# Start-up of a fused attention and two-layer MoE kernel: transposes of batch 0 reordered, weight blocks split in pairs

### What does this kernel compute?

```python
# attention, per batch and head: pooled (by 4) attention plus a band of +-3 tokens
q_d, k_d, v_d = (t.reshape(B, H, S // 4, 4, D).mean(axis=3) for t in (q, k, v))
out_up = np.repeat(softmax(scale * q_d @ k_d.T) @ v_d, 4, axis=2)
out_local = softmax(np.where(abs(i - j) < 4, scale * q @ k.T, -1e9)) @ v
x = (out_up + out_local)           # [2304, 512]
# first layer pair, d_ff 2048
r = np.maximum(x @ w_in, 0.0)
x = (s * (r * r) + b) @ w_out
# second layer pair, d_ff 1536
out = ((x @ w_a) * (x @ w_b)) @ w2
```

### Which lines change?

Seven things are altered, all in the boot or chunk 0, except that the order of the two transposes and of their evictions is swapped in every unit.

- A boot unit's pooled probabilities are transposed in the same tick as the local ones, behind them, and ScalarE evicts both before it goes on to the exponentials of the next unit.
- In the boot, q is transposed into bank 2 and k into banks 6 and 7 (before: both into 6), with the waits that this needs.
- ScalarE evicts q one boot tick earlier.
- Blocks split in the boot: three, at boot ticks 21, 26 and 32; before two, at ticks 17 and 22.
- The other blocks are split in pairs: high parts at the end of every even slot, low parts in the middle of the odd slot behind it, ahead of the squaring.
- Blocks are loaded in pairs in odd slots, and block 5 ahead of the slots.
- On ScalarE's DMA queue the second head's k goes ahead of the identity matrix.

```diff
-BOOT_BLOCK_TICKS = (-17, -12)
+BOOT_BLOCK_TICKS = (-13, -8, -2)
+        def turn_q_bank(u):
+            return 2 if alone(u) else 0
             load_q(5)
+            load_block1(5)
             for slot in range(SLOTS):
                 c, f = divmod(slot, F1)
-                if c == 0 and f + 5 < F1:
-                    load_block1(f + 5)
+                if c == 0 and f % 2 == 1:
+                    for block in range(f + 5, min(f + 7, F1)):
+                        load_block1(block)
...
             # turn_k
                 if alone(u):
                     past(pe, k_taken, m)
-                    past(pe, q_taken, u)
             # turn_q
-                if leads(u):
+                if alone(u):
+                    past(pe, q_taken, u)
+                elif leads(u):
                     pe.wait_ge(k_taken, pair(u) + 1)
...
-                    mm = nc.tensor.transpose(bank[:, turn_bank(u), w * WQ:(w + 1) * WQ],
+                    mm = nc.tensor.transpose(bank[:, turn_q_bank(u), w * WQ:(w + 1) * WQ],
             # scores
                     if u >= 2:
-                        pe.wait_ge(q_taken, PAIRS)
+                        pe.wait_ge(k_taken, PAIRS)
             # turn_local
-                if alone(u):
-                    past(pe, ptl_taken, u)
+                if u == 0:
+                    pe.wait_ge(q_taken, PAIRS)
+                elif alone(u):
+                    pe.wait_ge(ptl_taken, u)
             # TensorE's order
-                for u in at_tick(g, 11, 6):
-                    turn_pooled(u)
                 for u in at_tick(g, 10, 6):
                     turn_local(u)
+                for u in at_tick(g, 10, 6):
+                    turn_pooled(u)
             # ScalarE's order
-                for u in at_tick(g, 12, 6):
-                    take_pooled(u)
                 for u in at_tick(g, 11, 6):
                     take_local(u)
+                for u in at_tick(g, 11, 6):
+                    take_pooled(u)
...
-                for u in at_tick(g, 2, -4, TURN_SKEW):
+                for u in at_tick(g, 1, -4, TURN_SKEW):
                     take_q(u)
             # ScalarE, end of a slot
-                if c == 0 and f + BOOT_BLOCKS < F1:
-                    split_w_hi(f + BOOT_BLOCKS)
+                if c == 0 and f % 2 == 0:
+                    for block in range(f + 3, min(f + 5, F1)):
+                        split_w_hi(block)
             # VectorE, in a slot
                 attention(2 * slot)
+                if c == 0 and f % 2 == 1:
+                    for block in range(f + 2, min(f + 4, F1)):
+                        split_w_lo(block)
                 square(slot)
                 attention(2 * slot + 1)
                 split_g_lo(slot)
-                if c == 0 and f + BOOT_BLOCKS < F1:
-                    split_w_lo(f + BOOT_BLOCKS)
```

More of the change, by code:

```diff
@@ L659, in take_q @@
                 past(act, sl_ready, before(u))
-                nc.scalar.activation(kits[kit(u)]["qT"][:], bank[:, turn_bank(u), 0:HALF], ACT.Copy, scale=-SC)\
+                nc.scalar.activation(kits[kit(u)]["qT"][:], bank[:, turn_q_bank(u), 0:HALF], ACT.Copy, scale=-SC)\
                   .then_inc(q_taken, 1)
@@ L753, in take_acc @@
                     nc.scalar.activation(o_sb[:, o, :], ACC[o][:, 0:HALF], ACT.Copy).then_inc(acc_taken, 1)
+            act.dma_start(kits[0]["natk"][:, :, D:2 * D], k[0, 1].rearrange("(w t) d -> t w d", t=WQ)).then_inc(k_in[0], 16)
             act.dma_start(ident[:], identity).then_inc(ident_in, 16)
-            act.dma_start(kits[0]["natk"][:, :, D:2 * D], k[0, 1].rearrange("(w t) d -> t w d", t=WQ)).then_inc(k_in[0], 16)
             act.dma_start(kits[0]["natq"][:, :, D:2 * D], q[0, 1, 0:HALF].rearrange("(w t) d -> t w d", t=WQ))\
```

### What did one profiled run look like?

One profiled execution on the slowest core, in us unless ns is written; L12 is line 12 of the kernel. 1 busy time (PEld: TensorE's weight loads), 2 busy tenths in 40 slices (PEclk: granted clock), 3 DMA queues, 4 the chain that ended last, 5 costly groups with the idle time before them and its releaser, 6 DMA issues.

```text
span 1038.7 us, 17649 instructions
## 1 busy us (share of the span) xinstructions
PE 994.5 (96%) x7112; PEld 937.3 (90%) x7112; DVE 448.9 (43%) x874; ACT 390.0 (38%) x983; POOL 57.8 (6%) x72
## 2 busy tenths in 40 slices
PE   5689999999999999999999999999999999999997
PEld 4578899999999999999999898998998998998996
DVE  5577756555566556566455432112112112112111
ACT  4465645455454545444445332212212212212211
POOL 2200121001210012100000000000000000000000
PEclk9999999999999999999999999999999999999999
DMA  8234330111301113010054410100100100100000
GB/s 192 74 93 144 85 89 18 42 42 41 93 17 44 41 42 87 19 34 27 24 158 123 136 40 1 61 1 1 61 1 1 61 1 1 62 1 1 31 1 31
DMA packets 99393, 52.46 MB, mean 51 GB/s; under 512 B 60944, under 2 KB 93424, under 8 KB 99312
## 3 DMA queue, kind: packets, MB, share of 16 engines
q1 hardware_dynamic: 98272, 51.06, 17.4%
q10 hardware_dynamic: 1040, 0.29, 0.1%
HBM read 41.89 MB, written 9.44 MB: 49 GB/s over the span
## 4 chain that ended last, share of the span: by engine, by line
PE 85%; ACT 7%; DVE 4%; issue 3%; DMA 1%; POOL 0%; ACTq 0%; DVEq 0%
PE bank L624 29%; PE bank L594 17%; PE bank L580 16%; PE bank L638 13%; ACT sml L676 3%; PE bank L495 2%; PE bank L501 2%; PE bank L531 1%; PE bank L548 1%; ACT wx L726 1%; PE bank L541 1%; PE bank L475 1%; ACT smp L667 1%; ACT kT L655 1%; PE bank L519 1%
## 5 line engine op out<-in xcount | busy, mean ns | idle before, releaser
L624 PE MATMUL bank<-x_hi,wx 128*128 128x384 f32 x1152 | 306.4, 337 | 6.5 <-DVE x_lo L898 4.0
L594 PE MATMUL bank<-g_hi,wx 128*128 128x288 f32 x1024 | 232.2, 303 | 0.3 <-DVE o_sb L916 0.3
L580 PE MATMUL bank<-wx 128*128 128x288 f32 x1536 | 230.1, 299 | 0.8 <-ACT relu L741 0.8
L624 PEld LDWEIGHTS bank<-x_hi,wx 128*128 128x128 f32 x1152 | 209.5, 188 | 12.0 <-issue 9.1
L580 PEld LDWEIGHTS bank<-wx 128*128 128x128 f32 x1536 | 211.0, 189 | 4.7 <-ACT relu L741 1.0
L624 PE MATMUL bank<-x_lo,wx 128*128 128x384 f32 x576 | 193.3, 336 | 0.0
L594 PEld LDWEIGHTS bank<-g_hi,wx 128*128 128x128 f32 x1024 | 171.8, 189 | 4.3 <-issue 1.1
L955 DVE TENSOR_TENSOR prod<-bank,a_sb 128x384 f32<-128x384 f32 x72 | 40.1, 557 | 306.8 <-ACT a_sb L795 306.8
L594 PE MATMUL bank<-g_lo,wx 128*128 128x288 f32 x512 | 151.9, 297 | 0.0
L795 ACT ACTIVATE a_sb<-bank 128x384 f32<-128x384 f32 x72 | 35.4, 492 | 300.9 <-PE bank L624 300.9
L638 PE MATMUL bank<-wx,p_hi 128*128 128x512 f32 x432 | 134.5, 392 | 0.0
(11 more groups left out here) (61 smaller groups left out, 826.1 us busy)
## 6 DMA issues: line engine op xcount, KB each, us to landing
vnat<-in_v SPq DMA_DIRECT2D x32, 144.0 KB
o_transposed<-o_sb SPq DMA_DIRECT2D x8, 576.0 KB, 3.2
o_raw<-o_transposed SPq DMA_DIRECT2D x6, 768.0 KB, 4.6
out<-y SPq DMA_DIRECT2D x18, 256.0 KB, 2.2
natq<-in_q SPq DMA_DIRECT2D x63, 72.0 KB, 2.1
natk<-in_k SPq DMA_DIRECT2D x31, 144.0 KB, 2.7
vwin<-in_v SPq DMA_DIRECT2D x64, 51.0 KB
raw<-in_moe_w_a SPq DMA_DIRECT2D x12, 256.0 KB, 3.1
```

Of the source, the lines that this page charges most:

```text
L580: mm = nc.tensor.matmul(HB[:, 0:HALF], wi(w, kd, f), xs(x, c % 2)[:, kd], start=(kd == 0 and j == 0), stop=(kd == KD - 1 and j == 2))
L594: mm = nc.tensor.matmul(ACC[o][:, 0:HALF], wo(w, f, o), g[:, slot % GB, :], start=(f == 0 and j == 0), stop=(f == F1 - 1 and j == 2))
L624: mm = nc.tensor.matmul(dst[:, 0:CH2], wab(w, f, j * KD + kd), x[:, kd, :], start=(kd == 0 and m == 0), stop=(kd == KD - 1 and m == 2))
```

### What were the times without the change?

| what | value |
|---|---|
| median of 3 runs | 1041.26 us |
| profiled execution, its own time | 1040.69 us |
| its span | 1038.7 us |
| PE busy | 994.5 us (96%), 7112 instructions |
| DVE busy | 448.9 us (43%) |
| ACT busy | 390.0 us (38%) |
| POOL busy | 57.8 us (6%) |
| first up matmul of chunk 0 starts | 51.27 us |
| PE busy in tenths, first ten slices of 26 us | 5 6 8 9 9 9 9 9 9 9 |

### What was expected?

TensorE was taken to be full from the second chunk on, so only the boot and chunk 0 could gain. Boot 4.5 us (3, 1.2 and 0.3) plus chunk 0 3 us made 7.5 us: 1033.8 us, range 1030.0 to 1038.0.

### Faster or slower?

Run time went down by 1.0%.

The kernel takes 1030.37 us (median of 4 runs, 1029.87 to 1032.06) against 1041.28 us before: ratio 0.9898, 95% interval [0.9884, 0.9913], 10.9 us or 1.0% faster.

A forecast was written before the change was run, and what follows sets the result against it.

The forecast's parts named there:

- Order of the transposes: Boot: pooled probabilities turned right behind the local ones no longer hold up a later unit's scores; 1.5 us in two cycles, 3 us.
- q's own bank: Boot: a bank for q takes away part of the waits for kT, mostly hidden by the rest of the unit; 0.3 us.
- Boot blocks: Boot: one block of two no longer stands between exponentials and their sum; some 1.2 us of 0.95 and 1.23 us saved.
- Chunk 0: Chunk 0: splitting in pairs cuts TensorE's waits for x and pooled probabilities, 3.8 and 3.4 us; half taken, 3 us.
- The way to the other side: Seven odd slots: pairs of blocks hold up relu and squaring by 1.2 us, TensorE waits; 1043 us, chance of slower 0.04.

### Why was the prediction right in its direction, and where its terms were off?

The prediction was 1033.8 us in a range of 1030.0 to 1038.0 us; 1030.37 us was measured, inside the range and near its faster end. Faster was forecast, and for the right reason: TensorE is full from chunk 1 on, so what it gains before that stays. The lead of 11.0 us that the trace shows at 111 us was still 10.5 us at the end. The main cause of the gain is that the order of work no longer puts something that can wait ahead of something that TensorE waits for, in two places: in the boot (6.6 us in the trace, about 0.5 us of it by a higher clock in one unit), and at the weight blocks of chunk 0 (3.9 us in the trace: 5.6 us won, less what the first slots lose). With the blocks put back alone the kernel took 1036.59 us and with their new placing alone 1034.39 us, so they are worth 6.2 to 6.4 us of the 10.9.

Term by term:

- **Order of the transposes, forecast 3 us (1.5 us in each of two cycles).** Too large. Alone it brought nothing: 1040.49 us, ratio 0.9997 [0.9987, 1.0006]. Put back alone it cost 1.9 us (1032.25 us). The 7.3 us that TensorE spent waiting for the pooled probabilities were real, but behind most of that wait stood another: with the order alone, TensorE waits 3.9 us for the fourth unit's normalised local probabilities, since VectorE holds their sums back behind a block. The order pays when the rest is there: it shortens the boot by 0.7 us alone, by 1.4 us beside q's own bank, and by 2.5 to 3.2 us beside the bank and the blocks' new places. The cycles behind the first take 6.1 and 6.1 us after the change, 6.7 and 8.15 us with the order alone.
- **q's own bank, forecast 0.3 us ("the rest of the unit hides most of it").** This step failed. Alone it brought 3.0 us (1037.78 us), put back alone it cost 3.8 us (1034.2 us); it is the largest part of the boot. The prediction looked at the size of the wait for the evicted k and took what followed as slack. But with the bank alone the second unit's exponentials start 2.6 us earlier (19.24 us against 21.82). 1.0 us of it is won ahead of the first exponentials, where transposes of the first two units waited for the evictions of q and k. The rest comes from the second unit's scores: they stand in TensorE's order behind the third unit's q, and that q waited for ScalarE to finish the first unit's exponentials. They start at 13.38 us and not at 15.76.
- **Boot blocks, forecast 1.2 us.** Too small: it was 2.1 us where the rest of the change is there. One of the two blocks no longer stands between exponentials and sums, and such a cycle takes 8.2 us with its block and 6.1 without; with the blocks put back the boot ended 2.3 us later (47.00 us against 44.72). The forecast took off 1 us for other work of VectorE's, which wasn't there. With the new blocks alone the boot ended only 0.7 us earlier. The other part of the forecast held: the block left at boot tick 21 still costs the same. Moved out into a gap, on top of one high part moved into the boot, it gave another 2.7 us (1026.00 us against 1028.75), of which the trace shows 2.1 us to be the block's.
- **Chunk 0, forecast 3 us (half of the waits).** Right in mechanism, a little small: 3.9 us in the trace, and 3.4 us by the run that split one block a slot and took 1033.77 us. The regular waits for x are gone, and of those for the pooled probabilities 0.5 us of 3.4 are left, not half; a unit takes 16.3 us instead of 18.2, the next 17.3 instead of 18.5. The fear was that two low parts on VectorE would hold up the squaring. What held TensorE up was the two high parts on ScalarE, 1.99 us, ahead of relu and of the evictions of the fifth unit, and this in the first slots alone: 2.12 us of waiting and a stretch at the lower clock. Splitting one high part of the first pair in the boot won 1.6 us of it (1028.75 us).
- **The way to the other side** (pairs holding TensorE up in seven odd slots, 1043 us) did not come: pairs held TensorE up in the first slots alone.

The sum came out closer than its terms, and that is luck: the order was priced too high and the bank too low. They lie in one chain, where each part uncovers the next. Undone one at a time, the order, the bank and the blocks cost 3.2, 4.1 and 2.3 us of the boot, 9.6 us together; all three give 6.6 us. The trace after the change had a full-speed stretch in the second unit that these three had not; against the run with only the first loads' order put back, which hadn't it either and ended its boot at 45.41 us, they cost 2.5, 3.4 and 1.6 us, 7.5 us together, and all give 5.9. Either way neither the single effects nor their sum is the boot's gain. Not settled is how much of the spread between runs of one kernel (3.4 us with q's bank put back, 2.2 us after the change) comes from the clock in the boot and the first slots, and how much from the arrival of the first loads.

### What carries over to other kernels?

A wait that the profile names shows what was late last, not what is gained without it: look at the next thing in that engine's order, and at the next wait behind it, before pricing it, and expect chained fixes to pay together and not apart. On engines that work in order, put work with slack (weight splits, loads to come) where the latency chain leaves the engine idle, and in groups if that frees the places ahead of a reduction; then check that its data are there by then. Here a group of slack work of 1.99 us, put ahead of the first evictions of a new stage, cost 2.12 us of waiting and 1.13 us by the lower clock, more than its own length. And before two traces are compared stage by stage, look at the granted clock in each: here it made 0.5 to 0.8 us of difference between kernels that do the same work there.

### What did the runs show of the hardware?

- The granted clock that the page prints can be wrong ahead of the first record. Before the change it printed 1.00 for the whole span, where the first record stands at 54.8 us, while twelve up matmuls at 51.27 us took 3.25 us and later groups of the same twelve 1.75 to 1.86 us. After the change the same first group also takes 3.25 us, and there the page says which level it is:

```profile
44.70:48.00 3.30, 3.30 (x16) 3.27 (x15) 3.18 (x5) 1.60 (x6) 0.00 (x0) 0.50 0.19 43
```

  The records after the change show 1.2 GHz from 14.4 to 48.6 us. The Trainium skill, "TensorE: Matmul & The Clock Gate", "Part 1: The HAM clock gate (the "warmup" mystery)", has 1.2 and 2.4 GHz as the two levels of its table of states. This trace agrees in that its records show 0.50 and 1.00 and nothing else, and the same matmuls take 1.75 to 1.86 times as long at the lower one. In the page of the kernel before, the row PEclk should not have been read as full speed in the boot, where its matmuls took as long as at the lower level.
- Within the boot the clock differs between executions whose TensorE does the same work up to there. The granted clock was 1.00 from 11.0 to 14.4 us after the change, and from 11.7 to 18.5 us with block 0 moved into the gap and block 3 early; with the first loads' order put back, or with block 3 early alone, the second unit's scores took 0.48 us for the first and not 0.31. From the first to the second exponentials it was 7.3, 7.0, 7.8 and 7.8 us.
- TensorE can fall back to 1.2 GHz soon after it has come up to 2.4. After the change it idled 2.12 us up to 54.15 us, and the records then show 1.2 GHz from 55.4 to 58.8 us, so that twelve matmuls took 2.99 us instead of 1.86. With waits of 1.18 and 0.56 us at that place (block 3, or 3 and 4, split early) this group was at full speed. It isn't a matter of one wait's length: with the identity matrix put back, TensorE waited 0.60 us up to 48.52 and 0.90 us up to 49.89 us, and the clock was at 1.2 GHz from 50.3 to 53.7 us, twelve matmuls taking 2.90 us; and with the order alone, a wait of the same 1.18 us, up to 59.06 us, did have the lower clock behind it, from 60.5 to 63.9 us.
- Two loads of a block can take 3 us or more from issue to use when others are on the way: block 4 with blocks 3 and 4 early and block 0 in the gap, issued by 42.38 us, was there at 45.8 us, with the DMA engines 90% busy from 40 to 43 us.
